# Attention, routed experts and a gated layer on one core: routing in segments of six chunks, weight pieces two tiles ahead, one program, a list of tiles in two parts

## What was changed

Eight things change together. (1) Rows are chosen and numbered once for six chunks instead of for three, except the last sequence, in segments of four and two; the running sum over chunks becomes one scan, and the token numbers are written once. (2) The rows of all 24 chunks stay on chip (`x_all`), so the ring and its waits go; the scatters run later. (3) w1 and w2 of the first expert and the first two weight pieces are asked for during the attention, and in the expert stage the piece for tile t+2 is asked for when that of tile t has been split, where before the piece for tile t was asked for during tile t. (4) ScalarE makes the first w1's high part inside the last sequence. (5) Both parts are one program block, with no barrier between. (6) The list of tiles starts with 9 steps for the first 8 tiles; the other 35 steps run on VectorE after the low part of the first tile's rows. (7) The second half of the last expert tile's down product comes after the gated layer's first rows have been turned. (8) The attention loops over sequences are written out for TensorE, SyncE and GpSimd, and partly for ScalarE and VectorE.

```diff
-    SEG = NC // 2
-    SEGS = NT // SEG
+    LAST = (4, 2)
...
+        scope[0] = ExitStack()
+        x_all = sb("x_all", [P, NT, XW])
+        k_dec = sb("k_dec", [P, 2, PAIRS, 2, SLOT])
+        state = sb("state", [P, 2, PAIRS, 2, SLOT])
+        scope[0].close()
+        scope[0] = whole
         both_hi = sb("both_hi", [P, 2, KT * F2], F32R)
+        scope[0] = ExitStack()
+        sb("pieces_in", [P, 2 * PW])
+        turned_in = sb("turned_in", [P, RING, 2, PAIRS * P])
+        kT = sb("kT", [P, 2, PAIRS * P])
+        sb("pieces_out", [P, KT * F2 + 2 * PW - (2 * PW + (RING + 1) * 2 * PAIRS * P)])
+        att = sb("att", [P, 2, 2, PAIRS * P])
+        rT = sb("rT", [P, 3, PAIRS * P])
+        scope[0].close()
...
+        def load_w2(sp, e):
+            sp.dma_start(w2_in[:], w2[bass.ds(e, 1), :, :].rearrange("a (f p) n -> p (a f) n", p=P)).then_inc(w2_loaded, 16)
+
+        def load_piece(sp, t, par):
+            sp.dma_start(w_piece(both_raw, t), w_pieces[bass.ds(t, 1)].rearrange("t p a m -> (t p) a m")).then_inc(w_loaded[par], 16)
...
-        block = attention.enter_context(nc.Block())
...
-            sp.wait_ge(dec_ready, done(NT - 1))
-            load_w1(sp, 0, 0)
+            for b in range(B):
+                for c in range(NC):
+                    chunk(b, c)
+                    if b == 0 and 1 <= c <= 4:
+                        sp.wait_ge(zero_rows, 1)
+                        for e in range((c - 1) * E // 4, c * E // 4):
+                            sp.dma_start(sorted_rows[(e + 1) * REG:(e + 1) * REG + TT, :].rearrange("(h p) n -> p h n", p=P),
+                                         y_tok[:]).then_inc(tails_cleared, 16)
+                    if (b, c) == (1, 3):
+                        load_w1(sp, 0, 0)
+                    if (b, c) == (2, 0):
+                        load_w2(sp, 0)
+                    if (b, c) == (2, 3):
+                        load_piece(sp, 0, 0)
+                    if (b, c) == (3, 0):
+                        load_piece(sp, 1, 1)
             redoing = unsafe(sp)
-            for n in range(2):
-                sp.wait_ge(x_stored[n], 16 * NT // 2)
+            sp.wait_ge(x_stored, 16 * NT)
...
-            def sort_rows(b, c):
-                n = 2 * b + c // SEG
+            def sort_rows(i, n):
                 pool.wait_ge(route_step, ROUTE_STEPS * n + ROUTE_STEPS)
-                pool.wait_ge(tokens_ready, n + 1)
-                pool.sem_inc(pool_go, 1)
                 nc.gpsimd.indirect_dma_start(
-                    out=sorted_rows, out_offset=bass.IndirectOffsetOnAxis(ap=slot_i[:, c // SEG, c % SEG:c % SEG + 1], axis=0),
-                    in_=x_ring[:, c, :], in_offset=None,
-                    bounds_check=G * REG - 1, oob_is_err=False).then_inc(x_stored[c % 2], 16)
+                    out=sorted_rows, out_offset=bass.IndirectOffsetOnAxis(ap=slot_i[:, i:i + 1], axis=0),
+                    in_=x_all[:, i, :], in_offset=None,
+                    bounds_check=G * REG - 1, oob_is_err=False).then_inc(x_stored, 16)
...
+            for i in range(NT):
+                b, c = divmod(i, NC)
+                if i + 1 < NT:
+                    products(*divmod(i + 1, NC))
+                if c + 1 < NC:
+                    next_state(b, c)
+                if i + 1 < NT and (c + 2) % NC > 0:
+                    decayed_rows(*divmod(i + 1, NC))
+                if i == NC + 1:
+                    pool.wait_ge(tails_cleared, 16 * E)
+                if i >= NC + 2:
+                    sort_rows(i - NC - 2, (i - NC - 2) // NC)
             iota(e_no[:], [[1, E]], 0, 0)
             iota(thresh[:], [[TT, MORE]], TT, 0)
...
-            for c in range(1, NC):
-                sort_rows(B - 1, c)
+            for i in range(NT - NC - 2, NT):
+                sort_rows(i, min(i, NT - NC) // NC + (i >= NT - LAST[1]))
...
+            def number(route, n, size, i0):
+                step, exped, _, numbered, lead = route
 
                 def stepped(m):
                     dve.wait_ge(step, ROUTE_STEPS * n + m)
 
                 dve.wait_ge(numbered, n + 1 + lead)
-                nc.vector.tensor_tensor(upto_[:, 1, :], upto_[:, 0, :], ranks[:, 1, 0, :], ALU.add).then_inc(step, 1)
+                nc.vector.tensor_tensor_scan(upto[size][:].rearrange("p g n -> p (g n)"), fresh[size][:].rearrange("p g n -> p (g n)"),
+                                             counted[size][:].rearrange("p g n -> p (g n)"), 0.0, ALU.mult, ALU.add).then_inc(step, 1)
                 stepped(7)
-                nc.vector.tensor_tensor(upto_[:, 2, :], upto_[:, 1, :], ranks[:, 1, 1, :], ALU.add).then_inc(step, 1)
+                nc.vector.tensor_tensor(place[:, 0:size], ranks[:, 0:size], upto[size][:, :, 0:size].rearrange("p g n -> p n g"),
+                                        ALU.add).then_inc(step, 1)
                 stepped(8)
-                nc.vector.tensor_tensor(place[:], ranks[:, 0], upto_[:], ALU.add).then_inc(step, 1)
+                nc.vector.tensor_tensor(place[:, 0:size], place[:, 0:size], chosen[:, 0:size], ALU.mult).then_inc(step, 1)
                 stepped(9)
-                nc.vector.tensor_tensor(upto_[:, 0, :], upto_[:, 2, :], ranks[:, 1, 2, :], ALU.add).then_inc(step, 1)
-                nc.vector.tensor_tensor(place[:], place[:], chosen[:], ALU.mult).then_inc(step, 1)
+                nc.vector.tensor_reduce(slot_f[:, 0:size], place[:, 0:size], AX.X, ALU.add).then_inc(step, 1)
+                dve.wait_ge(exped, n + 1)
...
+                        masked(b + 1, 0)
+                    if c == 2 and not first:
+                        number(main_route, b - 1, NC, (b - 1) * NC)
...
+                    if c == 1 and first:
+                        settle()
+                    if c == 1 and not first:
+                        dve.wait_ge(logits_ready, done((b - 1) * NC + NC - 1))
+                        choose(main_route, b - 1, 0, NC)
+                    if c == NC - 1 and last:
+                        dve.wait_ge(logits_ready, done(NT - NC + LAST[0] - 1))
+                        choose(main_route, B - 1, 0, LAST[0])
+
+            batch(0, True, False)
+            with dve.Fori(1, B - 1) as b:
+                batch(b, False, False)
+            batch(B - 1, False, True)
             result(B - 1, NC - 1)
-            choose_rows(B - 1, 1)
-            number_rows(B - 1, 1)
+            number(main_route, B - 1, LAST[0], NT - NC)
+            dve.wait_ge(logits_ready, done(NT - 1))
+            choose(main_route, B, LAST[0], LAST[1])
+            number(main_route, B, LAST[1], NT - LAST[1])
+            redoing = unsafe(dve)
...
+            reached = upto[LAST[1]][:, :, LAST[1]]
+            dve.wait_ge(route_step, ROUTE_STEPS * (B + 1))
+            dve.wait_ge(route_consts, 15)
+            listed(dve, nc.vector.tensor_tensor(n_e[:], reached[:, 0:E], first_row[:, 0:E], ALU.subtract))
+            listed(dve, nc.vector.tensor_copy(n_skipped[:], reached[:, E:G]))
+            listed(dve, nc.vector.tensor_scalar(count[:, 0:E], n_e[:], float(TT), None, ALU.min))
+            places(dve, 0, E, n_skipped)
             w1_to_low(dve, 0, 0)
-            dve.wait_ge(route_step, ROUTE_STEPS * SEGS)
-            dve.wait_ge(route_consts, 9)
-            step(nc.vector.tensor_tensor(n_e[:], upto[:, 0, 0:E], first_row[:, 0:E], ALU.subtract))
-            step(nc.vector.tensor_scalar(count[:, 0:E], n_e[:], float(TT), None, ALU.min))
-            step(nc.vector.tensor_tensor(over[:], n_e[:].unsqueeze(2).to_broadcast([P, E, MORE]),
+
+        def listed(dve, ins):
+            list_steps[0] += 1
+            ins.then_inc(list_step, 1)
+            dve.wait_ge(list_step, list_steps[0])
+
+        def places(dve, t0, t1, before):
+            n = t1 - t0
+            shape = [P, n, 2]
+            listed(dve, nc.vector.tensor_tensor_scan(end_at[:, t0:t1], ones_t[:, 0:n], count[:, t0:t1], 0.0, ALU.mult, ALU.add))
+            listed(dve, nc.vector.tensor_tensor(start_at[:, t0:t1], end_at[:, t0:t1], count[:, t0:t1], ALU.subtract))
+            listed(dve, nc.vector.tensor_scalar(start_at[:, t0:t1], start_at[:, t0:t1], before[:], None, ALU.add))
+            listed(dve, nc.vector.tensor_tensor(put_at[:, t0:t1], start_at[:, t0:t1].unsqueeze(2).to_broadcast(shape),
+                                           place_no[:].unsqueeze(1).to_broadcast(shape), ALU.add))
+            listed(dve, nc.vector.tensor_tensor(empty[:, t0:t1], place_no[:].unsqueeze(1).to_broadcast(shape),
+                                           count[:, t0:t1].unsqueeze(2).to_broadcast(shape), ALU.is_ge))
+            listed(dve, nc.vector.scalar_tensor_tensor(scatter_row[:, t0:t1], empty[:, t0:t1], float(2 * REG), put_at[:, t0:t1],
+                                                  ALU.mult, ALU.add))
...
-
...
+            listed(dve, nc.vector.tensor_tensor(picked[:], hot[:], n_e[:].unsqueeze(1).to_broadcast(shape), ALU.mult))
```

(253 more changed lines are left out.)

372 lines of the change are left out of this document (147 added, 225 removed).

## The program it belongs to

```python
# attention: batch 4, 8 heads, 768 steps, head_dim 48
for t in range(S):
    kt, vt, rt = (k[:, :, t], v[:, :, t], r[:, :, t])
    cur = np.einsum('bhd,bhe->bhde', u[None] * kt, vt)
    y[:, :, t] = np.einsum('bhd,bhde->bhe', rt, state + cur)
    state = w[None, :, :, None] * state + np.einsum('bhd,bhe->bhde', kt, vt)
# x: 3072 tokens x 384. Routed experts: 8 experts, 1024 hidden
do_compute = x @ w_skip > 0          # the other tokens pass unchanged
logits = xc @ w_gate                 # xc = x[do_compute]
e_idx = np.argmax(logits, axis=1)
gate_w = softmax(logits)[chosen expert]
y[mask] = gate_w[mask, None] * (np.maximum(xc[mask] @ w1[e], 0.0) @ w2[e])
out[do_compute] = xc + y
# gated layer, 2048 hidden
h = x @ w_in
sp = np.where(h > 20.0, h, np.log1p(np.exp(np.minimum(h, 20.0))))
return (h * np.tanh(sp)) @ w_out
```

## Where the time went without the edit

| | |
|---|---|
| time, median of 3 | 794.9 us |
| profiled execution: its own time, and its span | 794.0 us, 792.2 us |
| busy: PE, DVE, ACT, POOL | 90%, 70%, 54%, 28% |
| mean granted TensorE clock | 0.967 of full speed |
| attention: last TensorE work | 174.3 us |
| experts: first TensorE work, last | 190.3 us, 354.9 us |
| gated layer | to 792 us |

### Its profile

The page is one execution under the profiler, slowest core; times in us unless marked ns, Lnnn a source line. Parts: engine busy times, 40 slices in busy tenths (PEclk is TensorE's granted clock), DMA queues, the critical chain, the costliest instruction groups (busy, mean ns, idle before and its releaser), DMA issues.

```text
span 792.2 us, 12306 instructions
## 1 busy us (share of the span) xinstructions
PE 711.1 (90%) x4436; PEld 660.4 (83%) x4436; DVE 552.8 (70%) x651; ACT 423.9 (54%) x614; POOL 219.4 (28%) x187
## 2 busy tenths in 40 slices
PE   4998998862999899868799999999999999999993
PEld 4988888862999889866689898998999899899983
DVE  6799898955677777552677776667776667777682
ACT  2333344340665555334686656677665667756650
POOL 5678787752042222240000030030012003001101
PEclk9999999995999999999899999999999999999997
DMA  7966666435766666511001011010101101000001
GB/s 242 308 224 211 208 209 210 154 131 183 280 234 235 231 233 234 175 52 46 1 0 41 1 41 40 0 40 0 40 0 39 40 0 40 0 1 11 31 0 41
DMA packets 36806, 83.29 MB, mean 105 GB/s; under 512 B 4074, under 2 KB 19580, under 8 KB 36770
## 3 DMA queue, kind: packets, MB, share of 16 engines
q1 hardware_dynamic: 31728, 70.85, 26.1%
q0 software_dynamic: 4096, 11.77, 3.9%
q10 hardware_dynamic: 946, 0.21, 0.2%
HBM read 67.89 MB, written 15.79 MB: 106 GB/s over the span
## 4 chain that ended last, share of the span: by engine, by line
PE 53%; DVE 9%; DMA 6%; ACT 4%; issue 3%; SPq 1%; POOL 0%; ACTq 0%; POOLq 0%; DVEq 0%
PE ps_h L1707 8%; PE ps_h L1709 8%; PE ps_h L1708 8%; DMA both_raw<-in_w_pieces 6%; DVE w_lo L1520 5%; PE ps_out L1724 4%; PE ps_out L1723 4%; PE ps_out L1725 4%; PE ps_x L1723 2%; PE ps_x L1725 2%; PE ps_x L1724 2%; PE ps_xb L1723 2%; PE ps_xb L1725 2%; PE ps_xb L1724 2%; PE ps_h L1698 1%
## 5 line engine op out<-in xcount | busy, mean ns | idle before, releaser
L1393 POOL DMA_INDIRECT out_rows<-res,ids x24 | 40.2, 1675 | 389.1 <-ACT res L1468 383.6
L1474 ACT ACTIVATE h<-ps_h 128x512 f32<-128x512 f32 x96 | 56.7, 599 | 122.3 <-PE ps_h L1709 100.7
L1707 PE MATMUL ps_h<-x_hi,both_hi 128*128 128x512 f32 x288 | 112.4, 390 | 2.6 <-issue 1.8
L1709 PE MATMUL ps_h<-x_hi,both_lo 128*128 128x512 f32 x288 | 112.3, 390 | 0.0
L1708 PE MATMUL ps_h<-x_lo,both_hi 128*128 128x512 f32 x288 | 112.1, 389 | 0.0
L1606 DVE SCALAR_TENSOR_TENSOR n<-e 128x2048 f32<-128x2048 f32 x24 | 55.0, 2292 | 45.6 <-ACT e L1478 45.6
L999 ACT ACTIVATE v_bonus<-v_in,bonus 128x48 f32<-128x48 f32 x192 | 45.9, 321 | 74.5 <-DVE bonus L717 68.3
L1602 DVE TENSOR_SCALAR e<-h 128x2048 f32<-128x2048 f32 x24 | 29.7, 1239 | 77.7 <-ACT h L1474 77.7
L1707 PEld LDWEIGHTS ps_h<-x_hi,both_hi 128*128 128x128 f32 x288 | 54.0, 188 | 13.6 <-issue 3.2
L1709 PEld LDWEIGHTS ps_h<-x_hi,both_lo 128*128 128x128 f32 x288 | 54.0, 188 | 11.6
L1708 PEld LDWEIGHTS ps_h<-x_lo,both_hi 128*128 128x128 f32 x288 | 54.1, 188 | 10.6
(11 more groups left out here) (210 smaller groups left out, 1866.9 us busy)
## 6 DMA issues: line engine op xcount, KB each, us to landing
turned_in<-in_turned_rk SPq DMA_DIRECT2D x24, 512.0 KB, 3.8
w_raw<-in_moe_w SPq DMA_DIRECT2D x8, 1536.0 KB, 11.0
w_in<-in_moe_w SPq DMA_DIRECT2D x8, 1536.0 KB, 6.4
rk_in<-in_rows_rk SPq DMA_DIRECT2D x24, 384.0 KB, 4.3
v_in<-in_rows_v SPq DMA_DIRECT2D x24, 256.0 KB, 4.7
both_raw<-in_w_pieces SPq DMA_DIRECT2D x8, 768.0 KB, 8.0
x<-sorted_rows SPq DMA_DIRECT2D x6, 772.0 KB, 4.5
sorted_rows<-y_tok SPq DMA_DIRECT2D x8, 386.0 KB, 8.8
```

What stands on the lines that cost most here:

```text
L1474: nc.scalar.activation(h2[:, q % 2, f, :], ps_h2[f][:], ACT.Copy).then_inc(h2_ready[f], 1)
L1707: nc.tensor.matmul(ps_h2[f][:], win_hi[:, j, cols], x2_hi[:, j, :], start=(j == 0), stop=False)
L1709: mm = nc.tensor.matmul(ps_h2[f][:], win_lo[:, j, cols], x2_hi[:, j, :], start=False, stop=(j == KT - 1))
```

## Expected

TensorE was taken to bound the kernel nearly everywhere, so gains come where it idles or runs slow. Terms: 13 (experts) + 3 (border) - 1 (moved list) + 2 (attention) = 17 us, so 778 us, range 766 to 789.

## Timing with the edit

New time over old: 0.9656, so faster.

The changed kernel takes 769.15 us (median of 4 runs) beside 796.02 us of the kernel before: a ratio of 0.9656, 95% interval 0.9604 to 0.9707, or 27 us less (23 to 32).

| stage, us | before | after | difference |
|---|---|---|---|
| attention, to TensorE's last work in it | 174.3 | 168.8 | -5.5 |
| border, to the first expert matmul | 16.0 | 14.8 | -1.2 |
| experts, to the first matmul of the gated layer's first product | 168.4 | 152.2 | -16.2 |
| gated layer, to the end of the span | 433.5 | 433.0 | -0.5 |

The account below looks back on a forecast made before the run.

Parts of the forecast that it names:

- 13 us in the expert stage: Expert stage: with pieces asked for two tiles ahead, TensorE's stalls and lost clock shrink, 13 us net.
- 3 at the border: Border between attention and experts: list and barrier leave the path, first expert matmul near 187.5 us, 3 us gained.
- 1 for the moved list: First expert tile: the 35 moved list steps keep VectorE until about 198 us, may delay its down product, 1 us lost.
- 2 in the attention: Attention: fewer small VectorE steps give perhaps 2 us; written-out loops and extra loads may take them back.
- 2 to 3 us of clock: Expert stage: lost clock that goes together with the stalls, 0.09 of 30 us.
- other loads or splits that would still cost: Expert stage: about 2 us taken off the gain for remaining costs, leaving 13 us net.
- this load would be asked for 1 to 2 us earlier: Border: two chunks at the end instead of three bring the load of the first rows forward 1 to 2 us.
- TensorE's start at 1.6 us after the last list step: Border of the kernel before: TensorE starts 1.6 us after the last list step, 16.0 us after its last attention work.
- The strongest case against it: Attention and experts: weight loads crowd, written-out code stalls 1 us in each of 24 chunks, w1 sets 20 us cycle; 802 us.

## Afterwards

### Why the prediction was right, and where its terms were off

The prediction was 778 us, 766 to 789, faster, as the sum of 13 us in the expert stage, 3 at the border less 1 for the moved list, and 2 in the attention. The kernel took 769.15 us, 27 us less than before (23 to 32), or 23.4 us by the two traces. Direction and range held; the sum of 17 was too small. Against the two traces it lacked 3.2 us in the expert stage, 3.5 in the attention and 1 for the list, and had 1.8 too much at the border; the errors cancel in part, which is luck.

**The main cause was named rightly: the weight piece asked for in its own tile.** Before, ScalarE waited 55.7 us in 8 waits for pieces that landed 8 us after they were asked for, and this made the tiles 19.8 us long from the third on; without the waits they take 17.5 us. With the pieces alone asked for two tiles ahead the kernel before became 17.5 us faster (ratio 0.9781), and with them alone put back the changed kernel kept only 10.1 of its 27 us (ratio 0.9873). From the first expert matmul to the gated layer the two kernels with the piece asked for in its own tile took 168.4 and 170.6 us, the four with pieces ahead 150.0 to 152.2.

**Its size was put too low, 13 for 16.2 us.** The prediction expected 13 us less idle time and 2 to 3 us of clock, and took 2 us off for other loads or splits that would still cost. These cost next to nothing: TensorE is busy for all of 221 to 320 us. Its idle time in the stage fell by 13.0 us (18.0 to 5.0), and the same 1021 matmuls ran 3.2 us shorter, at a mean clock of 0.96 in place of 0.95. In the three other kernels with pieces ahead these matmuls took 144.5 to 145.0 us at a clock of 0.98, where the changed kernel's trace has 147.2, so 18 us is as fair a size for this term as 16.

**The border was put too high, 3 for 1.2 us.** The prediction had the list and the barrier leave the path, which did happen: from the load of the first rows to the first expert matmul it is 3.3 us in place of 5.7. The step that failed is that this load would be asked for 1 to 2 us earlier, with two chunks left to scatter at the end instead of three. Counted from TensorE's last attention work it was asked for 1.1 us later (11.5 us after it, where it was 10.3): the last two scatters stand behind four others, six in a row, and the split of the first w1 (the making of its low part, 3.36 us on VectorE) now runs beside the very last one, which took 3.96 us where its neighbours took 0.97. In the kernel before, the split stood beside the last scatter but one and stretched it to 3.07 us, so the scatters bore this there too, and it grew by 0.9 us only. With the split held back until the last scatter had landed, that scatter took 0.97 us, the load was asked for 8.6 us after the last attention work, and the border shrank by another 2.7 us, from 14.8 to 12.1 us. So the split is what a change at this border has to move; the prediction did not name it. (It also put TensorE's start at 1.6 us after the last list step; that counts from the start of the step, and it is 1.4 us from its end.) The Trainium skill, SBUF — State Buffer, section "SBUF: two separate sides", says that while VectorE runs an operation in a 2-port mode, GpSimd is shut out of the port pair that the two share and can't write the descriptors of a DMA issued from its queue. The trace shows the same hold-up for an operation of another kind, a TENSOR_TENSOR on two SBUF operands: the scatter ended 0.8 us after the split did.

**The moved list cost nothing, where 1 us was put.** The 35 steps kept VectorE until 195.1 us, but in the changed kernel's trace TensorE did not wait in the first tile's down product; with the split held back it waited 0.4 us there. The one wait of 0.9 us for a low part of the hidden values, at 324.2 us, is in the last expert tile, and a wait like it (1.0 us) is also in the kernel before with the pieces alone asked for ahead, where the list had not moved.

**The attention was put too low, 2 for 5.5 us.** Fewer small routing steps on VectorE were given as the reason. But in the kernel before, TensorE waited five times, 1.3 to 2.2 us each, for the next keys, which stand behind those steps, and behind two of these waits the granted clock of the next 3 us was 0.64 and 0.59. TensorE's idle time between the first and the last chunk's results fell from 12.4 to 7.5 us. The 5.5 us are from one execution of each kernel: that stretch took 152.0 us in the kernel before and 155.5 us in the run that changes only its pieces, 146.6 us in the changed kernel and 143.6 us in the run that moves only its first w1's split, so by these four the gain lies between 5 and 12 us. With rows numbered in threes again the changed kernel lost 13 us, with pauses up to 4.3 us and the clock at 0.50 behind them: so in the changed attention the long segments are needed for the gain. But as the kernel before lost less with the same threes, what the segments alone gave there is not shown, and the shares of the other parts in the attention (rows kept on chip, later scatters, earlier loads, written-out loops) stay open.

**The strongest case against it** was that weight loads crowd the attention's own and w1, queued behind the piece, becomes the new cycle, with 802 us. That sum is 24 us on top of 778, so it still held the 13 us that such a cycle would have taken away. Neither came: 264 GB/s were moved from 240 to 280 us with TensorE full, and the attention with its extra loads was shorter.

**The gated layer's start** gained next to nothing from the moved half of the last down product. TensorE went 2.05 us without work ahead of the first rows' transposes; before, two gaps of 0.5 and 1.8 us lay around them. Only traces were compared here, no run undoes this part.

### What to carry to other kernels

A load asked for in the step that uses it can set the pace of every step although the DMA engines are far from full (62% busy here): look for a DMA that comes up in the chain once per tile, take its period, and ask for it one or two tiles earlier if there is room. Slack hides such a cycle in the first tiles, so judge by the later ones. When a serial piece is taken off a border, read which operation will stand beside the one that now ends it, above all a long two-input VectorE operation beside a GpSimd scatter.

### What the runs showed of the hardware

- A GpSimd scatter of 0.97 us takes 3.96 us when a VectorE operation of 3.36 us on two SBUF operands starts 0.23 us ahead of it, and 0.97 us again when that operation is moved away. It took 3.07 us where the operation had started 1.14 us ahead: in all five traces with the two side by side the scatter ended 0.8 to 0.9 us after the operation.
- VectorE's small steps and its key product stretch beside GpSimd's tensor operations: 0.17 us became 1.57 us, and the same `kT` product took 0.68 us alone or 1.48 us beside one.
- Pauses of 2 to 4 us of TensorE in the attention were followed by a clock of 0.5 for some us in some cases and not in others. With the same program in the attention up to the border, the chunks took 146.6 us in the changed kernel's profile and 143.6 us in that of the run with the later split; a gain of a few us there can't be read from one execution of each.
